# A recurrent attention's in-tile part shortened from 16 to 8 tokens, its third level moved to matmuls, and the schedule laid out anew

**Trace summary.** One profiled execution on the slowest core, in us unless ns is written; L12 is line 12 of the kernel. 1 busy time (PEld: TensorE's weight loads), 2 busy tenths in 40 slices (PEclk: granted clock), 3 DMA queues, 4 the chain that ended last, 5 costly groups with the idle time before them and its releaser, 6 DMA issues.

```text
span 1022.2 us, 18438 instructions
## 1 busy us (share of the span) xinstructions
PE 890.7 (87%) x7694; PEld 753.2 (74%) x7694; DVE 555.6 (54%) x790; ACT 371.9 (36%) x687; POOL 226.0 (22%) x130
## 2 busy tenths in 40 slices
PE   4289655979997999799979999999999999999997
PEld 4288544757775777577757788788898988888886
DVE  1975987588568846884788454345221222212122
ACT  1133153523553354335434544556222232222221
POOL 1251472265126602660266000000000000000000
PEclk8599786989998999899989999999999999999999
DMA  9654053300640054006400400140102020201001
GB/s 171 148 176 120 23 159 67 59 2 2 89 88 2 2 96 81 2 2 98 79 1 3 84 1 2 69 180 25 69 1 63 1 62 1 62 3 29 15 17 31
DMA packets 75363, 55.83 MB, mean 55 GB/s; under 512 B 55056, under 2 KB 63760, under 8 KB 74768
## 3 DMA queue, kind: packets, MB, share of 16 engines
q1 hardware_dynamic: 74512, 53.07, 23.1%
q10 hardware_dynamic: 768, 1.57, 1.0%
HBM read 41.94 MB, written 12.68 MB: 53 GB/s over the span
## 4 chain that ended last, share of the span: by engine, by line
PE 47%; DVE 8%; issue 2%; ACT 1%; DMA 0%; POOL 0%; SPq 0%; DVEq 0%; ACTq 0%; POOLq 0%
PE bank L1390 10%; PE bank L1389 10%; PE bank L1388 10%; PE bank L1132 5%; PE bank L1134 5%; PE bank L1133 5%; DVE leaf_scores L872 2%; DVE g_lo L980 1%; DVE state L953 1%; DVE gated L975 1%; PE bank L1048 1%; DVE y_rows L964 1%; PE bank L1084 1%; DVE x_lo L969 1%; PE bank L1072 0%
## 5 line engine op out<-in xcount | busy, mean ns | idle before, releaser
L1358 DVE TENSOR_TENSOR product<-bank,a_copy 128x512 f32<-128x512 f32 x48 | 33.2, 691 | 221.8 <-PE bank L1390 221.8
L1132 PE MATMUL bank<-x_hi,w_in_hi 128*128 128x512 f32 x288 | 124.4, 432 | 29.7 <-DVE gated L975 18.1
L758 ACT ACTIVATE g_hi<-gated 128x512 fp32r<-128x512 f32 x96 | 60.8, 633 | 188.5 <-DVE gated L975 188.5
L975 DVE SCALAR_TENSOR_TENSOR gated<-bank,gated 128x512 f32<-128x512 f32 x96 | 66.0, 688 | 98.3 <-ACT gated L752 97.9
L1133 PE MATMUL bank<-x_lo,w_in_hi 128*128 128x512 f32 x288 | 118.1, 410 | 0.0
L1134 PE MATMUL bank<-x_hi,w_in_lo 128*128 128x512 f32 x288 | 117.7, 409 | 0.0
L1132 PE MATMUL bank<-g_hi,w_out_hi 128*128 128x512 f32 x288 | 117.5, 408 | 0.0
L1134 PE MATMUL bank<-g_hi,w_out_lo 128*128 128x512 f32 x288 | 113.0, 393 | 0.0
L448 POOL TENSOR_TENSOR products<-q_leaf,k_leaf 128x768 f32<-128x768 f32 x48 | 98.6, 2077 | 65.2 <-DVE q_leaf L484 35.4
L1390 PE MATMUL bank<-y_hi,w_lo 128*128 128x512 f32 x288 | 112.8, 391 | 0.0
L1389 PE MATMUL bank<-y_lo,w_hi 128*128 128x512 f32 x288 | 112.7, 391 | 0.0
(11 more groups left out here) (125 smaller groups left out, 1590.1 us busy)
## 6 DMA issues: line engine op xcount, KB each, us to landing
v_rows<-in_v_dram SPq DMA_DIRECT2D x96, 48.0 KB, 2.6
middle<-middle_out SPq DMA_DIRECT2D x6, 768.0 KB, 4.1
w_rows<-in_moe_w_dram SPq DMA_DIRECT2D x8, 512.0 KB, 12.8
kq_raw<-in_k_dram SPq DMA_DIRECT2D x40, 96.0 KB, 5.6
f_raw<-in_f_logit_dram SPq DMA_DIRECT2D x40, 96.0 KB, 3.8
kq_raw<-in_q_dram SPq DMA_DIRECT2D x40, 96.0 KB, 3.3
out_dram<-out_rows SPq DMA_DIRECT2D x10, 384.0 KB, 4.4
w_in_raw<-in_moe_w_in_dram SPq DMA_DIRECT2D x3, 1024.0 KB, 9.5
```

The lines of the kernel that those rows point to most:

```text
L758: nc.scalar.activation(g[0][:, i % RING], gt[:, i % GATED], ACT.Copy).then_inc(sems["g_hi"], 1)
L975: nc.vector.scalar_tensor_tensor(gt[:, i % GATED], h_bank[i % 2][:, 0:UNIT], 1.0, gt[:, i % GATED], ALU.max, ALU.min).then_inc(sems["gated ...
L1132: nc.tensor.matmul(o, w[0], b[0], start=first, stop=False)
```

**Old kernel.**

| what | value |
|---|---|
| time, median of 2 runs | 1024.97 us |
| time of the profiled execution | 1023.93 us |
| its span | 1022.2 us |
| TensorE matmul busy | 890.7 us (87%) |
| VectorE busy | 555.6 us (54%) |
| ScalarE busy | 371.9 us (36%) |
| GpSimd busy | 226.0 us (22%) |
| bytes moved by DMA | 55.83 MB |

**Computes.**

```python
f = 1 / (1 + exp(-f_logit))                       # (4, 8, 768, 48), all inputs f32
for t in range(768):                              # per batch and head
    state = f[t][:, None] * state + outer(k[t], v[t])
    y[t] = q[t] @ state
x = y, heads joined                               # 3072 tokens x 384
h = x @ w_in                                      # 384 -> 2048
g = where(h >= 1, h, where(h <= -1, 0, (h + 1)**2 / 4))
x2 = g @ w_out                                    # 2048 -> 384
out = (((x2 @ w1) * (x2 @ w2)) @ w3) @ w_last     # 384 -> 1024 -> 1024 -> 384
```

**Modification.** The leaf's elementwise part ends at 8 tokens (four lanes of 16 tokens stay, with two leaves in each), so the eight products and eight sums of span 8 and its scaling are gone, and a level of 8 tokens is added on TensorE with its masked copy and its scalings. GpSimd makes all products of units 1 to 5 (VectorE made three of the 17). Two product slots replace three, and unit 0 has eight slots of its own. The prologue has 60 places. The main steps of a unit are laid from four places before its round to place 29, where they lay from 3 to 30. Loads of q, k and f are fewer and larger; those of unit 0 are issued first from both queues, f first.

```diff
-LEAF = 16
+LANE, LEAF = 16, 8
-BLOCK = (16, 32)
-SPANS = (1, 2, 4, 8)
-RING, GATED, SLOTS, STATES = 3, 2, 3, 3
+BLOCK = (8, 16, 32)
+SPANS = (1, 2, 4)
+RING, GATED, SLOTS, STATES = 3, 2, 2, 3
...
-        leaf_total = place("leaf_total", [P, R])
+        leaf_total = place("leaf_total", [P, LEAVES, R])
+        first_products = place("first_products", [P, 8, PIECE], over="w_in_lo")
...
-        leaf_pieces = [(0, 0), (0, 1)] + [(1, 0)] + [(2, n) for n in range(2)] + [(4, n) for n in range(4)] + [(8, n) for n in range(8)]
+        leaf_pieces = [(0, 0), (0, 1)] + [(1, 0)] + [(2, n) for n in range(2)] + [(4, n) for n in range(4)]
-        FIRST, LAST = -96, ROUND * (UNITS - 1)
+        FIRST, LAST = -60, ROUND * (UNITS - 1)
         MAIN_AT = {
-            None: (28, 28, 29, 30, 3, 4, 5, 6, 3, 7, 8, 9, 10, 12, 15, 17, 18, 19, 20, 19, 23, 20, 22, 25, 27, 13, 13, 16, 16),
+            None: (26, 27, 28, 29, -4, -4, -3, -3, -4, -2, -2, -1, -1, 1, 5, 9, 12, 12, 15, 15, 14, 19, 16, 18, 22, 24,
+                   1, 1, 5, 5, 9, 9),
...
         LEAF_AT = {
-            None: (8, 7, 11, 11, 11, 12, 15, 15, 17, 17, 17, 17, *(22,) * 8,
-                   13, 14, 14, 16, 17, 18, 19, 20, 21, 23, 24, 25, 26, 27, 28, 29, 30, 14, 16, 21, 30),
+            None: (8, 8, 11, 11, 11, 11, 15, 15, 19, 19, 19, 19, 13, 13, 14, 17, 18, 20, 21, 22, 23, 14, 18, 23),
...
-        ON_VECTOR_FIRST, ON_VECTOR = (0, 1, 2, 3, 4, 6, 7, 8), (2, 3, 4)
-        LAST_AT = 25
+        ON_VECTOR_FIRST, ON_VECTOR = (0, 1, 2, 3, 4), ()
+        LAST_AT = 13
...
         def slot(u, n):
+            if u == 0 and n < PIECES - 1:
+                return first_products[:, n]
             return products[:, (u * PIECES + n) % SLOTS]
...
-            load_leaf(sp, 0, q, first_q, "q_in")
+            load_leaf(sp, 0, f_logit, f_raw, "f_in", (0,))
+            load_leaf(sp, 0, k, first_k, "k_in", (0,))
+            load_leaf(sp, 0, q, first_q, "q_in", (0,))
+            wait(sp, "f_in", 0, per_unit["f_in"])
+            load_w3(0)
+            wait(sp, "q_in", 0, per_unit["q_in"])
             sp.dma_start(wl_raw[:], w_last.rearrange("(t p) n -> p t n", p=P)).then_inc(w_last_in, 16)
-            for t in range(4):
+            for t in range(1, 4):
                 load_w3(t)
...
-            load_leaf(act, 0, k, first_k, "k_in")
-            load_leaf(act, 0, f_logit, f_raw, "f_in")
+            load_leaf(act, 0, f_logit, f_raw, "f_in", (1,))
+            load_leaf(act, 0, k, first_k, "k_in", (1,))
+            load_leaf(act, 0, q, first_q, "q_in", (1,))
...
-                        act.wait_ge(joined_out, 16 * T2)
+                        act.wait_ge(turned, 2 * T2)
```

More of the change, by code:

```diff
@@ L60, in build @@
     T1, T2 = F1 // P, F2 // P
-    assert BLOCK[-1] * 2 == CHUNK and KD * P == DM and UNITS * UNIT == B * S and SIDES * PAIRS * CUT // LEAF == P
+    assert BLOCK[-1] * 2 == CHUNK and KD * P == DM and UNITS * UNIT == B * S and SIDES * PAIRS * CUT // LANE == P
     assert UNIT == GROUP and STEPS * P == UNIT
@@ L65, in build @@
     w_joined = nc.dram_tensor("w_joined", [P, T2, DM], F32, kind="Internal").ap()
-    leaf_kept = nc.dram_tensor("leaf_kept", [P, SIDES * LEAF * (LEAF + 1)], F32, kind="Internal").ap()
+    leaf_kept = nc.dram_tensor("leaf_kept", [P, SIDES * LANE * (LANE + 1)], F32, kind="Internal").ap()
     place = Memory(nc).place
@@ L91, in first_part @@
     R = HEAD_ROWS + D
-    HALF, LEVELS = CHUNK // 2, len(BLOCK)
-    ROWS = 2 * LEAF * D
+    HALF, LEVELS, LEAVES = CHUNK // 2, len(BLOCK), LANE // LEAF
+    ROWS = 2 * LANE * D
     PIECE = ROWS // 2
-    SCORE = LEAF * (LEAF + 1)
-    PER_CHUNK = CHUNK // LEAF
+    SCORE = LANE * (LANE + 1)
+    PER_CHUNK = CHUNK // LANE
     M = PAIRS * STEPS
@@ L111, in first_part @@
         kq_raw = place("kq_raw", [P, ROWS])
-        kn, qn = (place(f"{n}_leaf", [P, LEAF, R]) for n in "kq")
-        leaf_total = place("leaf_total", [P, R])
+        kn, qn = (place(f"{n}_leaf", [P, LANE, R]) for n in "kq")
+        leaf_total = place("leaf_total", [P, LEAVES, R])
         products = place("products", [P, SLOTS, PIECE])
@@ L129, in first_part @@
         first_q, first_k = (place(f"first_{n}", [P, ROWS], over="w_in_hi", skip=4 * ROWS * i) for i, n in enumerate("qk"))
-        late_q, early_k = (place(f"first_{n}", [P, LEAF // 2, R], over="w_in_hi", skip=4 * (2 * ROWS + i * LEAF // 2 * R))
+        late_q, early_k = (place(f"first_{n}", [P, LANE // 2, R], over="w_in_hi", skip=4 * (2 * ROWS + i * LANE // 2 * R))
                            for i, n in enumerate(("q_late", "k_early")))
+        first_products = place("first_products", [P, 8, PIECE], over="w_in_lo")
         wi_raw = place("w_in_raw", [P, KD, F1], over="w_in_lo")
@@ L237, in first_part @@
         MAIN_AT = {
-            0: (80, 80, 81, 82, 30, 31, 32, 33, 29, 33, 34, 34, 35, 37, 41, 44, 45, 50, 52, 47, 66, 60, 63, 69, 72, 38, 38, 42, 42),
-            None: (28, 28, 29, 30, 3, 4, 5, 6, 3, 7, 8, 9, 10, 12, 15, 17, 18, 19, 20, 19, 23, 20, 22, 25, 27, 13, 13, 16, 16),
+            None: (26, 27, 28, 29, -4, -4, -3, -3, -4, -2, -2, -1, -1, 1, 5, 9, 12, 12, 15, 15, 14, 19, 16, 18, 22, 24,
+                   1, 1, 5, 5, 9, 9),
+            0: (48, 49, 50, 51, 11, 12, 13, 14, 11, 15, 16, 17, 18, 20, 24, 28, 32, 33, 36, 37, 35, 41, 38, 40, 44, 46,
+                20, 20, 24, 24, 28, 28),
+            1: (27, 28, 29, 30, 2, 2, 3, 3, 2, 4, 4, 5, 5, 7, 10, 13, 16, 16, 19, 19, 18, 22, 20, 21, 24, 25,
+                7, 7, 10, 10, 13, 13),
         }
         LEAF_AT = {
-            None: (8, 7, 11, 11, 11, 12, 15, 15, 17, 17, 17, 17, *(22,) * 8,
-                   13, 14, 14, 16, 17, 18, 19, 20, 21, 23, 24, 25, 26, 27, 28, 29, 30, 14, 16, 21, 30),
[L244 to L247, removed]
-        }
-        ON_VECTOR_FIRST, ON_VECTOR = (0, 1, 2, 3, 4, 6, 7, 8), (2, 3, 4)
-        LAST_AT = 25
-        JOIN_AT = (24, 26, 30, 31, 34, 35, 36, 37, 38, 40, 41, 42, 43, 45, 46, 48, 48, 49, 50, 51, 52, 53, 54, 55, 56, 57,
-                   58, 59, 61, 63, 64, 65, 66, 67, 68, 70, 71, 72, 73, 74)
-        PIECE_AT = (62, 66, 70, 84, 85, 86, 88, 89, 90, 92, 93, 94, 95, 96)
[3 rows of a table added]
+        }
+        ON_VECTOR_FIRST, ON_VECTOR = (0, 1, 2, 3, 4), ()
+        LAST_AT = 13
+        JOIN_AT = (10, 14, 19, 19, 21, 22, 23, 23, 25, 25, 26, 27, 27, 29, 29, 30, 31, 31, 33, 34, 35, 37, 36, 37, 38, 39,
+                   39, 41, 42, 43, 43, 44, 45, 45, 46, 46, 47, 48, 49, 50)
+        PIECE_AT = (40, 42, 44, 52, 53, 54, 61, 63, 65, 67, 70, 73, 77, 81)
         main_places = sorted((ROUND * (u - 1) + at if u else FIRST + at, n, u)
@@ L357, in padded @@
         def padded(t, j, n):
-            return bass.AP(t, j * R, [[LEAF * R, P], [R, n], [HEAD_ROWS, 2], [1, D]])
+            return bass.AP(t, j * R, [[LANE * R, P], [R, n], [HEAD_ROWS, 2], [1, D]])
         def leaf_row(u, t, j):
[L363 to L366, removed]
+            half, at_ = j // (LEAF // 2) % 2, j // LEAF * (LEAF // 2) + j % (LEAF // 2)
+            if u == 0 and t is qn and half == 1:
+                return late_q[:, at_, :]
+            if u == 0 and t is kn and half == 0:
+                return early_k[:, at_, :]
             return t[:, j, :]
@@ L425, in product @@
             wait(eng, "k_copied", u, 1)
-            if u * PIECES + n >= SLOTS:
+            if later(u):
                 eng.wait_ge(sems["summed"], u * PIECES + n - SLOTS + 1)
@@ L429, in product @@
             if c == 0:
-                j = i * LEAF // 2
-                on.tensor_tensor(to.rearrange("p (a j d) -> p j a d", a=2, d=D), plain(raw_q(u))[:, j:j + LEAF // 2],
-                                 padded(kn, j, LEAF // 2), ALU.mult).then_inc(got, 1)
+                j = i * LANE // 2
+                on.tensor_tensor(to.rearrange("p (a j d) -> p j a d", a=2, d=D), plain(raw_q(u))[:, j:j + LANE // 2],
+                                 padded(kn, j, LANE // 2), ALU.mult).then_inc(got, 1)
             elif c == 1:
@@ L441, in product @@
                 last.then_inc(got, 1)
-            elif c == 4:
+            else:
                 ab, b = i // 2, i % 2
@@ L462, in sum_into @@
             if c == 0:
-                return bass.AP(aw, i * LEAF // 2 * (LEAF + 1), [[2 * SCORE, P], [SCORE, 2], [LEAF + 1, LEAF // 2]])
+                return bass.AP(aw, i * LANE // 2 * (LANE + 1), [[2 * SCORE, P], [SCORE, 2], [LANE + 1, LANE // 2]])
             if c == 1:
-                return bass.AP(aw, 1, [[2 * SCORE, P], [SCORE, 2], [2 * (LEAF + 1), LEAF // 2]])
+                return bass.AP(aw, 1, [[2 * SCORE, P], [SCORE, 2], [2 * (LANE + 1), LANE // 2]])
             if c == 2:
[L467 to L470, removed]
+                return bass.AP(aw, i * LANE + c, [[2 * SCORE, P], [2 * c * (LANE + 1), LANE // c], [1, c]])
+            return bass.AP(aw, i // 2 * SCORE + i % 2 * 2 * c * (LANE + 1) + c, [[2 * SCORE, P], [LANE, c], [1, c]])
         def decays(c, half):
@@ L480, in scaled @@
```

(84 more changed lines are left out.)

10 lines of the change are left out of this document (3 added, 7 removed), and 2 rows, old and new, of the table LEAF_AT.

**Outcome.** The kernel now needs 15.0% more time.

The kernel with the change takes 1178.3 us against 1024.97 us, 1.150 times as long (95% interval 1.1445 to 1.1547). It is slower by 153 us, and so is its profiled span: 1175.4 us against 1022.2.

A forecast was written before the change was run, and what follows sets the result against it. The prediction took rounds with a leaf to be bound by the order of VectorE's work. From 1025 us it took 36 us (9 in each of four rounds) and 15 us (prologue), giving 974 us, range 945 to 1008.

The forecast's parts named there:

- earlier: Prologue: earlier loads, with unit 0's shorter leaf and its own products' memory, take away part of TensorE's waits; 15 us together.
- The path to the other side: Whole kernel: TensorE waits 4 us more a round and the prologue loses 10 us, 1055 us; slower by over 2%: 0.08.
- The prologue gains 15 us: Prologue: part of TensorE's waits of 19.2 us for the turned weights' low part and 13.8 us for w3 goes, 15 us.
- Each round with a leaf gains 9 us: Four rounds with a leaf: some 6 us net come off VectorE and the k_cols wait shrinks; 9 us each, 36 us.
- TensorE's wait for k_cols: Attention path: up to 6.0 us of TensorE in each unit should shrink as main steps start before their round.
- 64 matmuls for the new level: New level on TensorE: 64 small matmuls are added, listed without a time of their own.
- The fifth round: Round with attention but no leaf: gains a level and loses a queue, counted as nothing.

**Why the prediction was wrong.**

A gain of 51 us was forecast, to 974 us, and the kernel lost 153. The main cause is the new form of the loads of q, k and f, which the forecast did not price at all: it counted the loads only as "earlier". They are as many and as large as before, but each load of 96 KB now has two pairs of heads as the outermost dimension of its source and runs on about 2 of the 16 DMA engines (mean busy share 0.13, 52 GB/s), where the old form, with 16 rows outermost, kept all busy at about 149 GB/s. Put alone into the kernel before (with one added wait for a copy of k), the new form took it from 1023.6 to 1191.1 us; taken out of the change alone, it took that from 1178.3 to 1034.7 us. It counts because q's landing starts the leaf on VectorE, which also makes the experts' gates: VectorE idled 13.5 us for q in a round and 7.4 us for the scores, whose loads now queue behind the slow ones (27.0 us in round 0); TensorE waited 10.4 and 5.5 us behind it and came back at the lower of its two clock levels (granted clock 0.86 of full speed in such a round against 0.96), and the round went from 100.5 to 123.9 us. Cutting each load in two, so that 16 rows are outermost again, gave 1050.6 us with the bytes in the same order.

Step by step:

- *The path to the other side: a longer chain of levels, two product slots, w3's loads behind unit 0's, 1055 us.* The side was right and the mechanism was not. With the old loads, all of these together and the gains of the change come to 1034.7 us, 11 us above the kernel before; 144 us of the loss have nothing to do with them.
- *The prologue gains 15 us.* Right in mechanism and size once the loads are as before: with them the first expert matmul with x_lo starts at 127.6 us instead of 141.7, 14 us earlier. With the new loads it starts at 191.7, 50 us later than in the kernel before: the forecast had put the form of the loads at nothing.
- *Each round with a leaf gains 9 us, 36 in all, because VectorE loses 6 us net.* This step failed on its own account. With the old loads, rounds 1 to 3 took 103.8 us each instead of 101.2 (by the copies of middle_out that end each round), and round 0, from the first expert matmul, 7 us more than before. VectorE did get lighter, by 7.8 us (72.4 to 64.6 us busy in a round), but that did not shorten the round: what it had to do came due at a worse time. The attention steps moved forward while the copy of k moved from place 7 to 8, q, which is loaded over k, landed later, and the work that it starts met the state updates on VectorE. Moving only the gates and that copy to places 4 and 5 brought the kernel to 1012.6 us. Some 14 of these 22 us were gained in rounds 1 to 3 (99.1 us each), and 5 fell before the first expert matmul, where nothing was moved. A round from storing to storing of the leaf scores took 99.0 us with that, 105.1 without and 100.5 in the kernel before. VectorE's same 94 instructions of a round also took 4.5 us less; the ones that had been long had run beside GpSimd's. How much of the gain that is was not told apart.
- *TensorE's wait for k_cols, up to 6.0 us in each unit, shrinks.* It went (5.9 us in a round of the kernel before), but with the old loads one of 10.8 us for k_rows stands in its place, behind VectorE, and 5.5 us with the gates and the copy moved.
- *What that round of 99.0 us leaves out.* It is 1.5 us below the old one, still not 9. The forecast spoke of 64 matmuls for the new level and gave them no time. There are 128, whose records add 2.0 us a round, and TensorE's busy time in a round is 89.9 us where it was 86.9. The 9 us were to come out of the 14.5 by which a round with a leaf was longer than one without (86.0 us); TensorE's own new work takes part of that. How much of the rest is the order of the places was not tried.
- *The fifth round, with attention and no leaf, gains nothing.* It lost 3 us with the old loads: 87.3 us between the copies of middle_out that bound it, 84.4 before.

The whole, by landmarks, with the old loads: first expert matmul 14 us earlier, the six rounds 18 us longer (127.6 to 723.1 us against 141.7 to 719.2), the second part 4 us longer; together 8 us in the profiled spans.

What could be read ahead of the result: the code of the two load helpers, a part of the diff that was not printed above, shows the outermost dimension of the source, the same bytes and the same number of loads. The Trainium skill says in "DMA: Bandwidth & Descriptors", section "Rules for kernel authors", that an outermost dimension smaller than 16 confines the whole transfer to at most that many engines. By that rule the load would have at most 2 engines, and this case's runs agree (0.13 of 16). With the rates that the runs have shown since, an estimate of the price of a unit is: 24 loads of 96 KB are 2.36 MB, 45 us at 52 GB/s against 16 us at 149 GB/s.

**What to carry to other kernels.**

Read the outermost dimension of both sides of every changed transfer before pricing anything else: with equal bytes and an equal number of loads, 2 instead of 16 there cost 144 to 168 us here. In the profile the sign is a busy DMA queue with a low share of the engines (0.13) and a queue that issues at the pace of its transfers (1.85 us a load instead of 0.45). Taking work off an engine shortens a stage only if that work comes due when others wait for it; here moving two steps by three or four places was worth 4.7 us a round in three rounds, while 7.8 us less of VectorE's work in each round had not made it shorter.

**What the runs showed of the hardware that was not expected.**

- About two DMA engines moved 52 GB/s, some 25 GB/s each, while sixteen moved 149 GB/s, 9 each. An estimate that scales the rate with the number of engines (149 x 2 / 16 = 19 GB/s) would have put the price far too high.
- Slow transfers slow the ones behind them in their queue, whose own form had not changed: eight loads of the scores took 14 us to issue behind the new loads and 5.8 behind the old ones, and in the changed kernel itself 4.8 where no load of q, k or f was ahead of them.
- The multiplication into q_leaf (128x1536) took VectorE 3.4 us when GpSimd began its products on the same landing, and 1.74 us in the run in which q had landed earlier. In that run GpSimd had no record from 479.03 to 486.68 us, and q_leaf ran from 482.48. The same goes for its neighbours: a g_lo took 2.3 us behind the 3.4 us q_leaf, still beside GpSimd's products, and 0.69 in most other places. GpSimd's two products took 5.2 us beside q_leaf and 3.6 without. No run changed GpSimd's work alone.
- The second part, whose code the diff doesn't touch, took 307.3 to 307.4 us from the last copy of middle_out in every kernel with the new leaf, whichever loads and places it had (303.0 in the kernel before). A 128x512 matmul has a mean of 394 to 395 ns there instead of 389 to 392. With the new loads alone it stayed short (303.0 us), so the loads are not the reason. What is, stays open; the tiles of the second part lie at other addresses, which was not tried.
